# Attention sums inverted in another layout, and one more unit of the turned weights left unsplit

### Which function is being tuned?

```
scores = scale * matmul(q_rot, k_rot.T)
scores = scores - max(scores, axis=-1)
attn = exp(scores)
attn = attn / (sum(attn, axis=-1) + 1e-09)
out = matmul(attn, v)
```

### What was edited?

Two things are changed, and the three orders with them.

First, DVE inverts the sums as 128 partitions by 5 columns, ahead of the turn; PE turns the inverted tile; ACT's O0 copies inverted sums into `o_lo`, and SP stores them from there. `sums` shrinks to 5 columns for each of two heads, and `inverted` is two 128 x 128 tiles, cleared once. SP raises `sums_stored` by 16 at the start, so its counts shift, and ACT waits before O0 for an older store, as DVE did before its inversion.

Second, unit 3 (key tile 0 of the second span) joins unit 0 in `WHOLE`: it has no L, its copy is float32, and V3 is an fp32 product with `raw_v`. `v_used` is raised behind V3 and not behind V0.

```diff
-    WHOLE = (0,)
+    WHOLE = (0, 3)
...
-    ORDER = steps("T0 T1 S0 P0 T2 S1 V0 T3 T4 V1 S2 V2 T5 S3 T6 P1 V3 T7 V4 S4 V5 V6 V7")
-    ACT_ORDER = steps("H0 H1 P0 H2 P1 P2 E0 H3 H4 E1 O0 H5 v0 E2 H6 H7 P3 E3 O1 E4")
-    DVE_ORDER = steps("M0 L1 L2 M1 P0 P1 L3 L4 P2 M2 O0 L5 M3 L6 L7 M4 P3 O1 I0")
+    ORDER = steps("T0 S0 T1 P0 S1 T2 V0 T3 V1 S2 T4 V2 T5 P1 S3 T6 V3 T7 S4 V4 V5 V6 V7")
+    ACT_ORDER = steps("H0 H1 v0 P0 P1 E0 H2 P2 H3 E1 H4 O0 H5 P3 E2 H6 H7 E3 O1 E4")
+    DVE_ORDER = steps("M0 I0 L1 M1 P0 L2 P1 P2 M2 L4 O0 L5 M3 P3 L6 L7 M4 O1")
...
-    LAST_DVE_ORDER = steps("L0 L1 X0 L2 X1 L3 O0 I0 X2 L4 X3 L5 X4 L6 X5 L7 X6 O1 X7")
+    LAST_DVE_ORDER = steps("I0 L0 L1 X0 L2 X1 L3 O0 X2 L4 X3 L5 X4 L6 X5 L7 X6 O1 X7")
...
-        sums = r("sums", [P, 2, P])
-        inverted = r("inverted", [P, P])
+        sums = r("sums", [P, 2, NT])
+        inverted = r("inverted", [P, 2, P])
...
-                sp.wait_ge(sum_inv, upto(it, kk, 1, 1))
+                sp.wait_ge(o_lo_ready, upto(it, kk, 2, 1))
                 at = kk % 2 * D
                 sp.dma_start(sum_rows[bass.ds(it * 2 + kk, 1), :].rearrange("o (t p) -> t (o p)", p=P),
-                             inverted[at:at + NT, :]).then_inc(sums_stored, 16)
+                             o_lo[at:at + NT, SUMS:SUMS + P]).then_inc(sums_stored, 16)
...
-                sp.wait_ge(sums_stored, it * 32 + (16 * kk + 16))
+                sp.wait_ge(sums_stored, it * 32 + (16 * kk + 32))
...
+            sp.sem_inc(sums_stored, 16)
...
-                if n == 0:
+                if n == WHOLE[-1]:
                     ins.then_inc(v_used, 1)
                 if keys[-1] == FULL and s == 0:
-                    pe.wait_ge(expd, upto(it, kk, NT, NT))
-                    ins = t.transpose(o_bank[:, SUMS:SUMS + P], sums[:, i, :], ident[:, :])
+                    pe.wait_ge(sum_inv, upto(it, kk, 1, 1))
+                    ins = t.transpose(o_bank[:, SUMS:SUMS + P], inverted[:, i, :], ident[:, :])
...
-                             accum_out=sums[0:m, i, D + tile:D + tile + 1]).then_inc(expd, 1)
+                             accum_out=sums[0:m, i, tile:tile + 1]).then_inc(expd, 1)
...
             def copy_o_lo(it, i, kk, s):
+                if s == 0 and not (isinstance(it, int) and it * 2 + kk < 2):
+                    act.wait_ge(sums_stored, it * 32 + 16 * kk)
...
+            act.wait_ge(sums_stored, 16 * HEADS + 16)
...
-            def invert(it, i, kk, first):
-
-                me = slice(i * D, i * D + NT)
-                dve.wait_ge(o_lo_ready, upto(it, kk, 2, 1))
-                if not first:
-                    dve.wait_ge(sums_stored, it * 32 + (16 * kk - 16))
-                d_.tensor_scalar(inverted[me, :], o_lo[me, SUMS:SUMS + P], 1e-9, None, ALU.add).then_inc(sum_plus, 1)
+            def invert(it, i, kk):
+
+                dve.wait_ge(expd, upto(it, kk, NT, NT))
+                me = inverted[:, i, D:D + NT]
+                d_.tensor_scalar(me, sums[:, i, :], 1e-9, None, ALU.add).then_inc(sum_plus, 1)
                 dve.wait_ge(sum_plus, upto(it, kk, 1, 1))
-                d_.reciprocal(inverted[me, :], inverted[me, :]).then_inc(sum_inv, 1)
+                d_.reciprocal(me, me).then_inc(sum_inv, 1)
...
             d_.memset(sums[:, :, :], 1.0)
+            d_.memset(inverted[:, :, :], 0.0)
```

More of the change, by code:

```diff
@@ L1133, in slot @@
                     elif what == "I" and weighing:
-                        invert(it, 1 - i, kk - 1, isinstance(it, int) and it * 2 + kk < 3)
+                        invert(it, 1 - i, kk - 1)
                     elif what == "P" and preparing:
```

### Where does the old version spend its time?

How to read it: one execution, slowest core, us unless ns; L and a number is a source line. 1 busy time by engine, 2 the same in 40 slices (tenths; PEclk the granted TensorE clock), 3 DMA queues, 4 the chain that set the end, 5 groups by cost and what they waited for, 6 DMA issues and landing times.

```text
span 1031.4 us, 21176 instructions
## 1 busy us (share of the span) xinstructions
PE 973.8 (94%) x7008; PEld 916.7 (89%) x7008; DVE 650.6 (63%) x1233; ACT 532.2 (52%) x1280; POOL 299.4 (29%) x291
## 2 busy tenths in 40 slices
PE   4999999999999979999999999999999999999997
PEld 4888788787788779999999998889999999999997
DVE  5999999999999979866787665563221221221220
ACT  3989989889989864544444442551121121131120
POOL 6777777777777243000000000540000000000000
PEclk9999999999999989999999999999999999999999
DMA  4232333232221101000000001310000000000000
GB/s 103 75 81 68 78 93 76 77 82 47 53 64 37 31 13 49 2 0 0 0 0 0 0 0 62 122 62 1 1 24 24 1 23 23 0 23 23 0 23 23
DMA packets 72957, 37.70 MB, mean 37 GB/s; under 512 B 63168, under 2 KB 64224, under 8 KB 72928
## 3 DMA queue, kind: packets, MB, share of 16 engines
q1 hardware_dynamic: 72640, 37.00, 13.4%
q10 hardware_dynamic: 288, 0.33, 0.1%
HBM read 32.51 MB, written 4.80 MB: 36 GB/s over the span
## 4 chain that ended last, share of the span: by engine, by line
PE 67%; DVE 16%; issue 11%; ACT 3%; DVEq 1%; DMA 0%; SPq 0%; ACTq 0%
PE psum L644 19%; PE psum L646 19%; PE psum L645 19%; DVE neg_max L1063 5%; PE psum L612 3%; DVE pT_lo L1080 3%; PE psum L594 2%; DVE qT L1036 2%; DVE kT_lo L1047 1%; PE psum L632 1%; DVE pT_hi L1080 1%; PE psum L583 1%; ACT pT_hi L859 1%; DVE inverted L1088 1%; PE psum L732 1%
## 5 line engine op out<-in xcount | busy, mean ns | idle before, releaser
L1012 ACT ACTIVATE h_hi<-psum 128x288 fp32r<-128x288 f32 x96 | 39.5, 411 | 245.8 <-PE psum L646 245.8
L612 PE MATMUL psum<-ident,probs 128*128 128x128 f32 x800 | 128.6, 283 | 24.8 <-DVE pT_lo L1080 23.0
L612 PEld LDWEIGHTS psum<-ident,probs 128*128 128x128 f32 x800 | 88.4, 141 | 55.8 <-DVE pT_lo L1080 43.4
L1063 DVE TENSOR_REDUCE neg_max<-psum 128x1 f32<-128x576 f32 (+1 forms) x160 | 119.1, 744 | 7.4 <-PE psum L594 5.0
L1256 DVE SCALAR_TENSOR_TENSOR h_lo<-psum,h_hi 128x288 fp32r<-128x288 f32 x96 | 44.0, 458 | 125.8 <-ACT h_hi L1012 125.8
L846 ACT ACTIVATE probs<-psum,neg_max 128x576 f32<-128x576 f32 (+1 forms) x160 | 117.4, 734 | 3.2 <-DVE neg_max L1063 2.4
L859 ACT ACTIVATE pT_hi<-psum 128x320 fp32r<-128x320 f32 (+3 forms) x224 | 99.2, 448 | 32.9 <-PE psum L612 30.5
L644 PE MATMUL psum<-u_hi,wc_hi 128*128 128x288 f32 x384 | 114.3, 298 | 0.2 <-DVEq L1250 0.2
L644 PE MATMUL psum<-h_hi,wc_hi 128*128 128x288 f32 x384 | 113.7, 296 | 0.0
L645 PE MATMUL psum<-u_lo,wc_hi 128*128 128x288 f32 x384 | 113.3, 295 | 0.0
L645 PE MATMUL psum<-h_lo,wc_hi 128*128 128x288 f32 x384 | 113.3, 295 | 0.0
(11 more groups left out here) (130 smaller groups left out, 2796.4 us busy)
## 6 DMA issues: line engine op xcount, KB each, us to landing
stage_w<-in_moe_w_ch_dram SPq DMA_DIRECT2D x8, 768.0 KB, 4.5
rb<-sum_rows SPq DMA_DIRECT2D x32, 144.0 KB, 3.1
out_dram<-stage_out SPq DMA_DIRECT2D x8, 576.0 KB, 3.7
raw_qk<-in_q_dram SPq DMA_DIRECT2D x32, 128.0 KB, 2.2
raw_qk<-in_k_dram SPq DMA_DIRECT2D x32, 128.0 KB, 2.4
raw_v<-in_v_dram SPq DMA_DIRECT2D x32, 128.0 KB, 2.4
w_raw<-in_moe_w_k_dram SPq DMA_DIRECT2D x4, 512.0 KB, 3.6
w_raw<-in_moe_w_v_dram SPq DMA_DIRECT2D x4, 512.0 KB, 3.5
```

The source lines that it names most:

```text
L612: ins = t.transpose(bank[:, at:at + P], probs[i][:, tile, at_key:at_key + P], ident[:, :])
L1012: a.activation(h2_hi[:, f, :], psum[:, f % 4, 0:HALF], ACT.Relu).then_inc(h2_hi_ready, 1)
L1063: d_.tensor_reduce(neg_max[0:m, at:at + 1], score_banks[at][0:m, :, 0:HALF], AX.XY, ALU.max, negate=True).then_inc(maxed, 1)
```

### How long did it take before?

| | us |
|---|---|
| median of 3 runs | 1031.25 |
| lowest, highest | 1030.89, 1031.88 |
| profiled execution, its own time | 1033.29 |
| its span | 1031.4 |

### What was predicted before the run?

DVE, 97% busy, was taken to set the 11.08 us loop slot. Slots of 10.45 us save 17.6 us, unrolled slots 1.5, the last slot 0.5: 19.6 off 1031.25 gives 1011.6 us, range 1000 to 1025.

### What happened to the run time?

Change in run time: -1.0%.

The changed kernel takes 1020.71 us (median of 4 runs, 1019.45 to 1022.72), before it 1031.24 (1030.89 to 1031.88). The ratio is 0.9899, 95% interval 0.9879 to 0.9919: 10.5 us less. Forecast were 19.6 us less. The sign, the range (1000 to 1025) and the stretch in which it happens were right; the size was nearly twice the measured one. The profiled execution took 1021.8 us, with a span of 1020.0.

The account below looks back on a forecast made before the run.

Parts of the forecast that it names:

- the forecast's own case: Attention loop slot falls from 11.08 to 10.2 to 10.7 us, time 1005 to 1019 us; chance 0.56.
- rival B: Lists catch or PE bounds; slot 10.7 to 10.95 us, 1022 us; sign: ACT waits over 0.5 us for PE's turns; 0.18.
- signs of being right: Loop: slot 10.2-10.7 us, ACT 95% or more, DVE below 92%, reciprocal 0.15-0.2, V3 0.54, prompt SP store, no v0 wait.
- its own 9.3 us: DVE's work per loop slot after the change: 10.71 - 1.37 + 0.40 - 0.40 = 9.3 us.
- I take 0.2: Time taken for DVE's new 128x5 add in the inversion: 0.2 us, between nothing and 0.43.
- the second estimate: By the Trainium skill's page, the new add and reciprocal take 0.07 us each, the inversion 0.2 us instead of 0.4.
- 0.5 us of it is covered: At the slot's start, 0.5 us of a held add falls in DVE's wait for ACT's second copy (H1).
- upper bound of 0.43: The old 5x128 add's time, 0.43 us, taken as the most the new 128x5 add costs.
- rival C: The short inversion is held by POOL's long products, 1.2 us more a slot; slot 10.9 to 11.0, 1027 us; chance 0.05.
- the chain through the end of the slot: From O0's end through DVE to ACT's E4: 4.7 us, against 4.5 for ACT alone; makes the slot 9.96 + 0.2.
- the 0.25 us added for waits: Allowance per loop slot for lists waiting on each other, raising 10.2 to 10.45 us; worth 7 us in all.
- rival D: Reload of v, begun only after V3, arrives late and ACT stands at v0; slot 11.7 us, time 1048 us; chance 0.06.

Follow-up runs that it names:

- E4: Not a run: ACT's last exponential step in a slot of the attention loop, 0.73 us in the prediction's sum.
- experiments 5 and 7: 5: inversion layout alone, unit 3 split, old orders except P3 and S0 steps moved, 1032.85 us. 7: changed kernel with reduction add, V4 ahead of S4, 1016.56 us.

### Why was the prediction right, and where it wasn't?

**The number.** The time, 1020.71 us, and the mean slot, 10.77, lie outside the forecast's own case (1005 to 1019, 10.2 to 10.7) and in the band of rival B (1019 to 1026, 10.7 to 10.95), which had 0.18. The range holds them because it was drawn to take in most of B. PE isn't the bound, though, and B's sign wasn't seen: ACT waits for PE's turns 0.11 us a slot (3.1 us in 28) and not more than 0.5. The lists do catch on each other at the slot's end, where ACT waits 0.43 us for V7. Of the signs of being right, DVE below 92% (90.9), the reciprocal and v0 without a wait were seen. ACT stood at 92.8% and not at 95, V3 took 0.64 us and not 0.54, and SP's store came 6.3 us behind O0 (231.41 for an O0 that ended at 225.13), behind the loads of v, q and k; no wait of PE, ACT or DVE for it shows.

**The bound.** Right that DVE's list set the slot and that its relief would make the kernel faster. Wrong that its own 9.3 us were then out of the way: 9.79 were measured, and the 0.49 between are the held add (19.11 us busy from 40 to 340 us, 0.68 a slot, where 0.2 was taken).

**The inversion.** The step that failed: "I take 0.2" for the add. The reciprocal was right at 0.19 us, and the second estimate, 0.07 us for each of the two, was too short for both (0.16 and 0.19). The "0.5 us of it is covered" was too small rather than too large, as 0.7 us of the hold alone cost nothing. The upper bound of 0.43 was itself a mean with holds in it: unheld, the 5x128 add takes 0.20 us. Rows 10 and 11 had shown a hold to its end, and I kept it as a bound and as rival C at 0.05. Rival C was part of the truth: 11 of 28 slots, 0.38 us each.

**The rest of the sum.** The forecast slot was 10.45 us. An unheld slot inside the loop takes 10.49. This fits the chain through the end of the slot, H5, L5, M3, P3, L6, L7, V7, O1, E4; ACT's wait for V7 there, 0.43 us a slot, is the 0.2 us worked out and more. But the 0.25 us added for waits was a guess, so that the sum met 10.49 is partly luck. Missing were terms: 0.28 us in every second slot (14, 3.9 us), for which the sum had no term and of which the way back of the loops is about half, the hold (4.3 us with 0.39 in 11 slots) and 28 x 0.04 (1.1 us). That is 9.3 us, and the loop fell short by 28 x (10.77 - 10.45) = 9.0.

**Which part brings it.** This was wrong in its working, though not in its sum. It credited the inversion with 1.0 us a slot and L3 with 0.40. Measured alone they bring 0.4 and 1.9 us in all; together with the old orders 15.3. L3's gain was hidden for the most part by the old inversion's add, held up to 1.47 us at the slot's end: without the add that kernel takes 1011.24 us. The layout's gain was hidden in part by its own held add (9.1 us where the kernel before had 5.8) and in part, it seems, by the ring T5, H5, v0, E2, which hung on L3; the two weren't separated. That the forecast slot came near is because it followed ACT's list and not DVE's.

**The orders.** I took them as neutral but for PE's switches. They cost 4.3 us against the old ones by the medians (ratios 0.9899 and 0.9849), 5.2 with the reduction in both (0.9861 and 0.9813). The moved P3 shortens a wait of DVE ahead of M0 that cost little (10.36 us a slot with it) and, as far as experiments 5 and 7 show, brings one of ACT ahead of O1 that costs more.

**Late reload (rival D).** It didn't happen. SP's issue of the last loads of v, and ACT's v0 of the next slot:

```profile
227.52 1.14 SPq L370 DMA_DIRECT2D raw_v<-in_v_dram  x2
```
```profile
231.10 0.46 ACT L873 ACTIVATE v_pair<-raw_v 128x320 fp32r<-128x320 f32 x1
```

Issued by 228.66 and landed 1.9 us later at the median, some 230.6; v0 starts at 231.10 without a wait on it. The room was 0.5 us, a little less than the 0.7 to 1.2 worked out.

**PE (rival B).** At 10.40 us busy in 10.77 it was in the middle of the forecast 10.3 to 10.5, and it isn't the bound: the kernel with the old orders turns in 10.36. V3's 0.64 us to the next start instead of 0.54 is one small part of it.

**The end.** 2.0 us were forecast for the unrolled slots and the last one, 2.8 came. In the last slot before the change two of the gated block's splits took 1.52 us beside POOL's work, where they take 0.45 otherwise; in the changed kernel none does. That is 2.1 us of DVE's time that no term of the sum had.

### What carries over to other kernels?

An engine at 97% can be relieved for nothing: with the layout alone 14.2 us of DVE's busy time went and the time stayed. Before a saving is booked, name what the next instruction on that engine waits for, and what the moved one will run beside.

A short operation that is held while POOL works can last as long as POOL's operation; write it in a form that isn't held (here a reduction) before moving it about. How long it is held shifts with every change elsewhere (5.8 us in the kernel before, 11.0 with one unit unsplit), so take the hold out before comparing what two changes bring.

And reorder only the step that is shown to be late, since an order that repairs one wait can make a dearer one.

### What did the runs show of the hardware?

An add of SBUF data by DVE was held until POOL's running operation ended: 5x128 up to 1.47 us and 128x5 up to 1.32 us, against 0.20 and 0.16 us unheld. The reciprocal on the same data (0.190 to 0.194 us in 32) and the reduction (0.153 to 0.168 us in 32) never were, at the same places. DVE's subtractions with both inputs in SBUF were held too: k_lo of the gated block takes 0.45 us at the median and, in the changed kernel, 2.84 us from 381.37 on, beside a subtraction of POOL that runs from 380.85 to 383.89. The Trainium skill (SBUF — State Buffer, SBUF: two separate sides) says that a VectorE instruction in a 2-port mode, or one with two SBUF inputs against a GpSimd operation that reads SBUF, and the GpSimd operation take a shared pair of ports for a whole instruction, and that the other fully blocks. The traces agree, down to the end of the hold (219.82 + 1.26 = 221.08 behind POOL's 221.05), though no row shows in which mode the add ran.

The reciprocal's time went by the elements in a row of a partition and not by all elements: 128 on each of 5 partitions 0.94 us, 5 on each of 128 partitions 0.19, with 640 elements in both.

The way back of the loops of PE, ACT and DVE cost the slot that crosses it 0.10 to 0.14 us (10.45 against 10.35, 10.74 against 10.60).
